# Half of one layer's fp32 down matmuls rewritten as three float32r products of high and low parts

## The chip, the cores and the metric

The kernel runs on one core of a Trainium2 chip. The metric is the device time of one execution in microseconds (us); the median of three runs stands for a kernel. Five engines work side by side, each through its own queue in order: TensorE (PE: matmuls, with the weight loads shown apart as PEld), VectorE (DVE), ScalarE (ACT), GpSimd (POOL) and SyncE (SP, which only issues transfers here). They are held together by semaphores that the kernel sets and waits on by hand.

## The reference

A grouped causal convolution of 7 taps over the sequence, followed by two wide two-layer networks in a row, on 8192 tokens of width 192 with a hidden width of 2048:

```python
def _attn_ref(x, weight):            # softmax over the taps, then a causal convolution of 7 taps
    out = np.einsum('hk,bskhg->bshg', w, x_unf)

def _moe_ref(x, w_in, w_out):        # layer 1
    h = x @ w_in
    g = h * (1.0 / (1.0 + np.exp(-1.702 * h)))
    return (g @ w_out).astype(np.float32)

def _moe2_ref(x, w_in, w_out, a, b): # layer 2
    h = x @ w_in
    P = a[0] + a[1] * h + a[2] * h2 + a[3] * h3
    Q = 1.0 + np.abs(b[0]) * np.abs(h) + np.abs(b[1]) * h2
    g = P / (Q + 1e-06)
    return (g @ w_out).astype(np.float32)
```

## The kernel before, in words

Tokens are handled in 16 tiles of 512 (`NT`), feature-major: the 192 features are 128 rows plus 64 rows, and the 2048 hidden features are 16 blocks of 128, taken two at a time as a "duo" (`DUOS` = 8 per tile, 128 in all). The program is one long software pipeline of steps, n = 8 i + s, where i is the tile of layer 1 and s = 0 to 7 the duo in it. Every engine has its own `step` function. The first three tiles and the last ones are written out, and the tiles between run in a loop of two.

What TensorE does in step n, in this order: transposes, in some steps (input tiles in s = 7 and 0 by `S_XT`, finished output tiles in s = 5 and 6 by `S_YT`, all through the one bank `turned`); `up` of layer 1 for duo n (8 float32r matmuls of 128x128 by 128x512: L267 to L270); `up` of layer 2 for duo n-10 (8 more); `up_rest` for both (L275, 64 rows, two at a time side by side); `down_b` of layer 2 for duo n-12 and of layer 1 for duo n-1 (L287, 64 columns each in fp32, the two layers side by side); then `down_a` of layer 1 for duo n-1 and `down_a` of layer 2 for duo n-12 (L281, 128 columns, fp32, two matmuls each, summed in the bank `acc_a` of its layer over the 16 blocks of a tile). In the trace each fp32 matmul stands as two records, each with its weight load.

The inputs of `up` are held as a float32r high part and a low part (value minus high part), and `up` sums three products for the first 128 rows. The down matmuls use plain fp32 `g` and `down`.

ACT in step n: for layer 2, once `h2_ready` says that `up_rest` is done, `t1` (L457), a square (L468) and an absolute value (L470, increments `h2_read`); then layer 1's Gelu of duo n (L475), which increments `g1_ready`; then what the step has besides: at s = 0 the high part of layer 2's input from `acc_a` (L479) and a copy of transposed input, at s = 7 another such copy (L433), at s = 5 and 6 copies of transposed output (L486, L488, which increment `y_ready`; TensorE's next transposes into `turned` wait for that), at s = 6 also the high parts of the next tile's convolution (L441 to L444); then L497 and L499, two squares that need `m` from POOL, and L504, the seed of a reciprocal.

POOL in step n: one product `m` (L729), which starts when L470 is done and on which L497 waits.

DVE in step n: at s = 0 the high and low part of 64 rows of layer 2's input (L612, L614), once layer 1's last `down_b` is done; then L619, L621, L622, L626 (needs L497), L630 (needs L499, writes layer 2's `g` and increments `g2_ready`, on which TensorE's `down_b` of the next step waits), at s = 0 also L633; L639 (needs L504); at s = 6 the low parts of the next tile (L596 to L601); and last the operations of the next tile's convolution, 21 in number, of which `CONV_AT` says how many go into which step: operations `CONV_AT[s]` to `CONV_AT[s+1]` stand at the end of step s. Most are `tap`s, alternately on 128x512 (`conv_a`) and on 128x256 (`conv_b`), L569 and L570.

Of the kernel before, what the change touches and what calls it, by code (L numbers as in the profile page):

```python
# [6 lines left out]
F32 = mybir.dt.float32  # L7
# [6 lines left out]
P = 128  # L14
NT = 512
# [35 lines left out]
def build_program(nc, x, weight, w_in1, w_out1, w_in2, w_out2, coef_a, coef_b, out):  # L51
# [15 lines left out]
    NX = 2 * taps + 7  # L67
    CONVOLVED = NX - 2

    CONV_AT = (0, 3, 7, 10, 13, 17, NX, NX, NX)  # L70
    CONV_AT_FIRST = (0, 0, 0, 0, 7, 14, NX, NX, NX)
    scale_c, b1, d1, b2, d2 = reciprocal_factors()
    root_c = scale_c ** 0.5
# [14 lines left out]
    with ctx:  # L88
        def sb(name, shape, dt=F32):
            return ctx.enter_context(nc.sbuf_tensor(name, shape, dt))  # L90
# [4 lines left out]
        def sem(name):  # L95
            return ctx.enter_context(nc.semaphore(name))
# [17 lines left out]
            l.acc_a = pb("acc_a" + n, [P, NT])  # L114


        up_b_lo = sb("up_b_lo", [P, FF], F32R)

        acc_b = pb("acc_b", [P, NT])
# [36 lines left out]
        ident_cleared = sem("ident_cleared"); ident_ready = sem("ident_ready")  # L156
        root_ready = sem("root_ready"); abs_ready = sem("abs_ready"); halo_cleared = sem("halo_cleared")
        setup_dve = sem("setup_dve"); setup_act = sem("setup_act")
        h1_ready = sem("h1_ready"); g1_ready = sem("g1_ready"); g1_used = sem("g1_used")
        acc1_b_done = sem("acc1_b_done"); x2_b_hi_done = sem("x2_b_hi_done")  # L160
        x2_hi_done = sem("x2_hi_done"); x2_lo_done = sem("x2_lo_done")
        h2_ready = sem("h2_ready"); h2_read = sem("h2_read"); t1_ready = sem("t1_ready")
# [97 lines left out]
        def _(pe):  # L260
# [16 lines left out]
            def down_a(l, d, slot):  # L277

                for k in range(2):
                    f = 2 * d + k  # L280
                    last = mm(l.acc_a[:], l.down[:, f, 0:P], l.g[:, slot, k, :], start=f == 0, stop=f == STEPS - 1)  # L281
                return last

            def down_b(l, d, slot, k):

                f = 2 * d + k
                return mm(acc_b[l.acc_row:l.acc_row + DB, :], l.down[:, f, P:D], l.g[:, slot, k, :],  # L287
                          start=f == 0, stop=f == STEPS - 1)
# [38 lines left out]
            def step(i, s, p):  # L327
# [65 lines left out]
                if live(v1):  # L393
                    if e1 == 0:
                        wait(pe, x2_hi_done, i)
                        wait(pe, x2_lo_done, 2 * i)
                    down_a(L1, e1, (s - LAG_DOWN1) % 2).then_inc(g1_used, 1)
                if live(v2):
                    down_a(L2, e2, (s - LAG_DOWN2) % 2).then_inc(g2_used, 1)

# [17 lines left out]
        def _(act):  # L418
# [40 lines left out]
            def step(i, s, p):  # L459
# [12 lines left out]
                if live(e):  # L472
                    act.wait_ge(h1_ready, e + 1)
                    wait(act, g1_used, e - 1)
                    fn(L1.g[:, (s - LAG_GELU) % 2, :, :], L1.h[:], ACT.Gelu_apprx_sigmoid).then_inc(g1_ready, 1)  # L475
                if s == S_X2 and tile_live(t):
                    act.wait_ge(g1_used, DUOS * i)
                    wait(act, h2_ready, DUOS * (t - 1))
# [49 lines left out]
            for i in range(FIRST):  # L528
                if i == 1:

                    act.wait_ge(root_ready, 1)
                    act.reg_load(scale_root, root[0:1, 1:2].bitcast(I32))
                    act.reg_load(scale_b0, par[0:1, 4:5].bitcast(I32))
                    act.reg_load(scale_a3, par[0:1, 3:4].bitcast(I32))
                for s in range(DUOS):
                    step(i, s, i % 2)
                    if i == 0 and s in S_WEIGHTS2:
                        weights_hi(L2, S_WEIGHTS2.index(s), stage2, w2_hi)
            with act.Fori(0, (LAST - FIRST) // 2) as j:
# [9 lines left out]
        def _(dve):  # L549
# [54 lines left out]
            def step(i, s, p, conv, at):  # L604
# [30 lines left out]
                if live(u):  # L635
                    dve.wait_ge(seed_ready, u + 1)
                    dve.wait_ge(t3_ready, u + 1)
                    wait(dve, g2_ready, u - 1)
                    stt(zu, tu, par[:, 0:1], seed, ALU.add, ALU.mult).then_inc(z1_ready, 1)  # L639
                if s == S_X1 and tile_live(i + 1):  # L640
                    split_x1(i + 1, 1 - p)
                for op in conv[at[s]:at[s + 1]]:
                    op().then_inc(conv_steps, 1)

            def tile_steps(i, p):
                conv = conv_ops(i + 1) if tile_live(i + 1) else []
                at = CONV_AT_FIRST if isinstance(i, int) and i == 0 else CONV_AT
                for s in range(DUOS):
                    step(i, s, p, conv, at)
# [123 lines left out]
```

## Time and profile before

| | us |
|---|---|
| runs (3) | 1369.91, 1370.47, 1372.64; median 1370.47 |
| the profiled execution | 1370.77, of which the span from first to last instruction is 1368.5 |
| TensorE busy in the span | 1321.6 (97%) |
| VectorE busy | 1110.2 (81%) |
| ScalarE busy | 966.7 (71%) |
| GpSimd busy | 322.6 (24%) |

Times in the rows are from the start of the span. "Idle before" in a row is how long the engine had been idle when the instruction began, and what ended that. A busy PE here says only that matmuls follow each other; their recorded ends are modelled, so the distance from one start to the next is the measure used below. A weight load begins when the matmul before it in the array begins, so that starts of loads tell starts of matmuls.

### The profile page before, as it was taken

To read this page: it belongs to the slowest core of one execution; us is meant where nothing else is said; L and a number is where in the kernel's file an instruction comes from. 1 tells how busy PE (TensorE), PEld (TensorE's weight loads), DVE (VectorE), ACT (ScalarE), POOL (GpSimd) and SP (SyncE) were. 2 spreads that over 40 slices of the span, in tenths; PEclk is the share of its full clock that TensorE was granted. 3 is DMA by queue.
4 is the path that set the end of the run, shared out by engine and by line. 5 is a ranking of instruction groups with operands and counts; after the bars stand their busy time and mean duration, and the time that the engine had idled before them with its cause. 6 is when DMAs were issued, how large, how long until landed. Compare 5 with 4: busy or idle time off the path is not lost. (4 is left out here: it accounts for less than half of the span.)

```text
span 1368.5 us, 14943 instructions
## 1 busy us (share of the span) xinstructions
PE 1321.6 (97%) x4800; PEld 698.8 (51%) x4800; DVE 1110.2 (81%) x1223; ACT 966.7 (71%) x1144; POOL 322.6 (24%) x148
## 2 busy tenths in 40 slices
PE   3999999999999999999999999999999999999885
PEld 2445555555555555555555555555555555555431
DVE  4339898888889888888888888888888888877894
ACT  4337777777777777777777777777777777777683
POOL 3202222222222222222222222222222222222222
PEclk9999999999999999999999999999999999999997
DMA  7100000000000000000000000000000000000000
GB/s 198 52 12 0 12 1 24 1 23 1 12 11 0 23 0 23 0 11 11 0 23 0 23 0 11 11 0 23 0 22 3 12 1 0 12 1 12 0 12 11
DMA packets 32884, 20.38 MB, mean 15 GB/s; under 512 B 10321, under 2 KB 30801, under 8 KB 32849
## 3 DMA queue, kind: packets, MB, share of 16 engines
q1 hardware_dynamic: 32372, 19.93, 5.2%
q8 instruction: 19, 0.31, 0.1%
q14 instruction: 16, 0.13, 0.0%
q10 hardware_dynamic: 477, 0.01, 0.0%
HBM read 13.64 MB, written 6.29 MB: 15 GB/s over the span
## 5 line engine op out<-in xcount | busy, mean ns | idle before, releaser
L729 POOL TENSOR_TENSOR work<-work 128x1024 f32<-128x1024 f32 x128 | 303.4, 2370 | 987.8 <-ACT work L470 936.9
L281 PE MATMUL acc_a<-g,down 128*128 128x512 f32 x1024 | 478.5, 608 | 0.0
L281 PEld LDWEIGHTS acc_a<-g,down 128*128 128x128 f32 x1024 | 183.9, 190 | 293.9 <-issue 293.9
L287 PE MATMUL acc_b<-g,down 128*64 128x512 f32 x1024 | 271.6, 607 | 13.9 <-DVE g L630 12.2
L619 DVE TENSOR_TENSOR work<-work,h 128x1024 f32<-128x1024 f32 x128 | 156.4, 1222 | 136.6 <-ACT work L470 135.8
L457 ACT ACTIVATE work<-h,par 128x1024 f32<-128x1024 f32 x128 | 142.7, 1115 | 171.7 <-PE h L275 170.7
L267 PE MATMUL h<-x_a_hi,up_a_hi 128*128 128x512 f32 x512 | 235.0, 459 | 22.3 <-DVE x_b L601 15.5
L497 ACT ACTIVATE work<-work 128x1024 f32<-128x1024 f32 x128 | 135.9, 1062 | 157.3 <-POOL work L729 156.9
L268 PE MATMUL h<-x_a_lo,up_a_hi 128*128 128x512 f32 x512 | 201.8, 394 | 0.0
L269 PE MATMUL h<-x_a_hi,up_a_lo 128*128 128x512 f32 x512 | 201.3, 393 | 0.0
L270 PE MATMUL h<-x_b,up_b_hi 128*128 128x512 f32 x512 | 200.4, 392 | 0.0
L621 DVE SCALAR_TENSOR_TENSOR work<-work,par,h 128x1024 f32<-128x1024 f32 x128 | 164.0, 1281 | 4.5
L630 DVE SCALAR_TENSOR_TENSOR g<-work 128x1024 f32<-128x1024 f32 x128 | 156.9, 1226 | 12.6 <-DVE work L626 1.9
L639 DVE SCALAR_TENSOR_TENSOR work<-work,par 128x1024 f32<-128x1024 f32 x128 | 163.7, 1279 | 1.1 <-ACT work L504 1.1
L626 DVE SCALAR_TENSOR_TENSOR work<-work 128x1024 f32<-128x1024 f32 x128 | 156.2, 1220 | 9.9 <-ACT work L497 9.9
L475 ACT ACTIVATE g<-h 128x1024 f32<-128x1024 f32 x128 | 132.5, 1035 | 37.4 <-PE h L275 37.4
L622 DVE SCALAR_TENSOR_TENSOR work<-work 128x1024 f32<-128x1024 f32 x128 | 156.2, 1220 | 0.0
L287 PEld LDWEIGHTS acc_b<-g,down 128*64 128x64 f32 x1024 | 68.6, 136 | 146.5 <-issue 124.8
L504 ACT ACTIVATE work<-work 128x1024 int32<-128x1024 int32 x128 | 133.6, 1044 | 2.9 <-DVE work L622 2.9
L499 ACT ACTIVATE work<-work 128x1024 f32<-128x1024 f32 x128 | 133.6, 1043 | 0.0
L470 ACT ACTIVATE work<-h 128x1024 f32<-128x1024 f32 x128 | 131.1, 1024 | 0.0
L468 ACT ACTIVATE work<-h 128x1024 f32<-128x1024 f32 x128 | 129.9, 1015 | 0.0
(80 smaller groups left out, 939.2 us busy)
## 6 DMA issues: line engine op xcount, KB each, us to landing
out<-y_out SPq DMA_DIRECT2D x16, 384.0 KB, 2.5
x_in_a<-in_x SPq DMA_DIRECT2D x16, 256.0 KB, 2.8
down<-in_moe_w_out SPq DMA_DIRECT2D x8, 384.0 KB, 6.6
x_in_b<-in_x SPq DMA_DIRECT2D x32, 64.0 KB, 2.5
work<-in_moe_w_in SPq DMA_DIRECT2D x8, 256.0 KB, 4.3
work<-in_moe_w_in SPq DMA_DIRECT2D x16, 128.0 KB, 4.7
wts<-in_weight ACTq DMA_DIRECT2D x2, 0.4 KB
wts<-in_weight SPq DMA_DIRECT2D x2, 1.3 KB
```

The costliest lines, as they stand in the source:

```text
L267: mm(h, l.up_a_hi[:, cols], l.x_a_hi[:, p, :], start=True, stop=False)
L268: mm(h, l.up_a_hi[:, cols], l.x_a_lo[:, p, :], start=False, stop=False)
L269: mm(h, l.up_a_lo[:, cols], l.x_a_hi[:, p, :], start=False, stop=False)
L270: mm(h, l.up_b_hi[:, cols], l.x_b[:, p, :], start=False, stop=False)
L281: last = mm(l.acc_a[:], l.down[:, f, 0:P], l.g[:, slot, k, :], start=f == 0, stop=f == STEPS - 1)
L287: return mm(acc_b[l.acc_row:l.acc_row + DB, :], l.down[:, f, P:D], l.g[:, slot, k, :], start=f == 0, stop=f == STEPS - 1)
L619: tt(tu, tu, h, ALU.mult).then_inc(t2_ready, 1)
L621: stt(tu, tu, par[:, 1:2], h, ALU.add, ALU.mult).then_inc(t3_ready, 1)
L622: stt(sk, ab, 1.0 + 1e-6, sk, ALU.add, ALU.add).then_inc(q_ready, 1)
L630: stt(gv, s2, d2, zv, ALU.add, ALU.mult).then_inc(g2_ready, 1)
L639: stt(zu, tu, par[:, 0:1], seed, ALU.add, ALU.mult).then_inc(z1_ready, 1)
L729: tt(m, sq[(s - LAG_RATIO) % 2], seed, ALU.mult).then_inc(m_ready, 1)
```

## The change

From duo 8 on (tile 1 and later), `down_a` of layer 1 becomes `down_a_split`: the first of its two blocks stays one fp32 matmul; the second is three float32r matmuls, high weights by high `g`, low weights by high `g`, high weights by low `g`. Tile 0 keeps the old form.

The parts come from new operations. ACT makes the high part of `g` (`g_hi`, 128x512) right behind the Gelu, and first waits for that Gelu to be complete. DVE makes the low part (`g_lo`) behind L639, once `g_hi` is there. TensorE waits for `g1_lo_ready` right ahead of `down_a_split`. The parts of the weights are made once: the high part by ACT at the end of step 6 of tile 0 (128x1024), the low part by DVE ahead of tile 1. `CONV_AT` goes from (0, 3, 7, 10, 13, 17, ...) to (0, 3, 8, 11, 14, 17, ...), which puts 5, 3, 3, 3 operations in steps 1 to 4 where 4, 3, 3, 4 stood.

```diff
-    CONV_AT = (0, 3, 7, 10, 13, 17, NX, NX, NX)
+    CONV_AT = (0, 3, 8, 11, 14, 17, NX, NX, NX)
...
+            def down_a_split(d, slot):
+
+                acc = L1.acc_a[:]
+                mm(acc, L1.down[:, 2 * d, 0:P], L1.g[:, slot, 0, :], start=d == 0, stop=False)
+                mm(acc, down_hi[:, d, :], g_hi[:, slot, :], start=False, stop=False)
+                mm(acc, down_lo[:, d, :], g_hi[:, slot, :], start=False, stop=False)
+                return mm(acc, down_hi[:, d, :], g_lo[:, slot, :], start=False, stop=d == DUOS - 1)
...
-                    down_a(L1, e1, (s - LAG_DOWN1) % 2).then_inc(g1_used, 1)
+                    if isinstance(v1, int) and v1 < DUOS:
+                        down_a(L1, e1, (s - LAG_DOWN1) % 2).then_inc(g1_used, 1)
+                    else:
+                        pe.wait_ge(g1_lo_ready, v1 - DUOS + 1)
+                        down_a_split(e1, (s - LAG_DOWN1) % 2).then_inc(g1_used, 1)
...
-                    fn(L1.g[:, (s - LAG_GELU) % 2, :, :], L1.h[:], ACT.Gelu_apprx_sigmoid).then_inc(g1_ready, 1)
+                    slot = (s - LAG_GELU) % 2
+                    fn(L1.g[:, slot, :, :], L1.h[:], ACT.Gelu_apprx_sigmoid).then_inc(g1_ready, 1)
+                    if not (isinstance(i, int) and i == 0):
+                        act.wait_ge(g1_ready, e + 1)
+                        fn(g_hi[:, slot, :], L1.g[:, slot, 1, :], ACT.Copy).then_inc(g1_hi_ready, 1)
...
+                    if i == 0 and s == DUOS - 2:
+                        fn(down_hi[:], L1.down[:, 1::2, 0:P], ACT.Copy).then_inc(down_hi_done, 1)
...
+                if live(n) and not (isinstance(i, int) and i == 0):
+                    slot = (s - LAG_GELU) % 2
+                    dve.wait_ge(g1_hi_ready, n - DUOS + 1)
+                    tt(g_lo[:, slot, :], L1.g[:, slot, 1, :], g_hi[:, slot, :].bitcast(F32), ALU.subtract)\
+                        .then_inc(g1_lo_ready, 1)
...
+                if isinstance(i, int) and i == 1:
+                    dve.wait_ge(down_hi_done, 1)
+                    tt(down_lo[:], L1.down[:, 1::2, 0:P], down_hi[:].bitcast(F32), ALU.subtract)
```

## Rows read from the trace of the kernel before

**Rows 1.** Page, part 1; and one tile by stretch: length, busy per engine, clock.

```profile
PE 1321.6 (97%) x4800; PEld 698.8 (51%) x4800; DVE 1110.2 (81%) x1223; ACT 966.7 (71%) x1144; POOL 322.6 (24%) x148
...
646.79:726.80 80.01, 80.01 (x301) 43.02 (x300) 68.86 (x76) 59.52 (x70) 18.94 (x8) 1.00 0.03 10
```

**Rows 2.** Timeline, PE: second and last of 16 float32r matmuls of one step.

```profile
703.58 0.39 PE L268 MATMUL h<-x_a_lo,up_a_hi 128*128 128x512 f32 x1
...
706.78 0.39 PE L270 MATMUL h<-x_b,up_b_hi 128*128 128x512 f32 x1
```

**Rows 3.** Timeline, weight loads: third and eighth of `down_a`, then the second of `up`.

```profile
710.16 0.19 PEld L281 LDWEIGHTS acc_a<-g,down 128*128 128x128 f32 x1 [0.24 <-issue]
...
712.31 0.19 PEld L281 LDWEIGHTS acc_a<-g,down 128*128 128x128 f32 x1 [0.24 <-issue]
...
713.16 0.19 PEld L268 LDWEIGHTS h<-x_a_lo,up_a_hi 128*128 128x128 f32 x1 [0.24 <-issue]
```

**Rows 4.** Timeline, PE: from `up_rest` to `down_b` to `down_a` in step 0.

```profile
707.10 0.73 PE L275 MATMUL h<-x_b,up_b_lo 64*128 64x512 f32 x4
707.76 1.94 PE L287 MATMUL acc_b<-g,down 128*64 128x512 f32 x8
709.63 3.70 PE L281 MATMUL acc_a<-g,down 128*128 128x512 f32 x8
```

**Rows 5.** Timeline, PE: `down_b` of steps 3, 6, 7 and 1.

```profile
657.28 1.94 PE L287 MATMUL acc_b<-g,down 128*64 128x512 f32 x8
...
687.48 1.94 PE L287 MATMUL acc_b<-g,down 128*64 128x512 f32 x8
...
697.72 1.94 PE L287 MATMUL acc_b<-g,down 128*64 128x512 f32 x8
...
717.66 1.94 PE L287 MATMUL acc_b<-g,down 128*64 128x512 f32 x8
```

**Rows 6.** Timeline, DVE: step 2, and the first operation of step 3.

```profile
650.63 1.22 DVE L619 TENSOR_TENSOR work<-work,h 128x1024 f32<-128x1024 f32 x1 [1.77 <-ACT work L470]
...
655.53 1.23 DVE L630 SCALAR_TENSOR_TENSOR g<-work 128x1024 f32<-128x1024 f32 x1
656.68 1.28 DVE L639 SCALAR_TENSOR_TENSOR work<-work,par 128x1024 f32<-128x1024 f32 x1
...
660.47 1.22 DVE L619 TENSOR_TENSOR work<-work,h 128x1024 f32<-128x1024 f32 x1 [0.79 <-ACT work L470]
```

**Rows 7.** Groups by line and form: the two kinds of convolution taps.

```profile
L570 DVE SCALAR_TENSOR_TENSOR conv_a<-xt_a,wts,conv_a 128x512 f32<-128x512 f32 x96 | 71.7, 747 | 0.0
L570 DVE SCALAR_TENSOR_TENSOR conv_b<-xt_b,wts,conv_b 128x256 f32<-128x256 f32 x96 | 46.1, 480 | 0.0
```

**Rows 8.** Waits (who for whom: us, times, longest); timeline, ACT and DVE, step 6.

```profile
ACT work L497 <- POOL work L729: 156.9, 112, 4.4
...
690.44 1.04 ACT L475 ACTIVATE g<-h 128x1024 f32<-128x1024 f32 x1
...
691.76 0.67 ACT L441 ACTIVATE x_a_hi<-conv_a 128x512 fp32r<-128x512 f32 x1
...
694.70 1.23 DVE L626 SCALAR_TENSOR_TENSOR work<-work 128x1024 f32<-128x1024 f32 x1 [0.37 <-ACT work L497]
...
696.02 1.23 DVE L630 SCALAR_TENSOR_TENSOR g<-work 128x1024 f32<-128x1024 f32 x1
```

**Rows 9.** Timeline, DVE, step 0, where layer 2's input is split.

```profile
709.84 0.69 DVE L612 CAST x_b<-acc_b 64x512 fp32r<-64x512 f32 x1 [1.62 <-PE acc_b L287]
...
716.29 1.23 DVE L630 SCALAR_TENSOR_TENSOR g<-work 128x1024 f32<-128x1024 f32 x1 [0.19 <-DVE work L626]
...
718.04 1.27 DVE L639 SCALAR_TENSOR_TENSOR work<-work,par 128x1024 f32<-128x1024 f32 x1
```

**Rows 10.** Timeline, ACT and PE: output copy of step 5, transposes of step 6.

```profile
681.44 0.31 ACT L488 ACTIVATE y_out<-turned 128x128 f32<-128x128 f32 x1
...
682.72 0.38 PE L307 MATMUL turned<-ident,y_a 128*128 128x128 f32 x2
```

More of the change, by code:

```diff
@@ L114, in build_program @@
             l.acc_a = pb("acc_a" + n, [P, NT])
+        down_hi = sb("down_hi", [P, DUOS, P], F32R)
+        down_lo = sb("down_lo", [P, DUOS, P], F32R)
+        g_hi = sb("g_hi", [P, 2, NT], F32R)
+        g_lo = sb("g_lo", [P, 2, NT], F32R)
         up_b_lo = sb("up_b_lo", [P, FF], F32R)
@@ L158, in build_program @@
         setup_dve = sem("setup_dve"); setup_act = sem("setup_act")
-        h1_ready = sem("h1_ready"); g1_ready = sem("g1_ready"); g1_used = sem("g1_used")
+        g1_hi_ready = sem("g1_hi_ready"); g1_lo_ready = sem("g1_lo_ready")
+        down_hi_done = sem("down_hi_done"); h1_ready = sem("h1_ready"); g1_ready = sem("g1_ready"); g1_used = sem("g1_used")
         acc1_b_done = sem("acc1_b_done"); x2_b_hi_done = sem("x2_b_hi_done")
```

## The prediction

> **What bounds the kernel now.** I read the busy shares first, then one tile as a stretch of its own, then the timeline of that tile engine by engine. TensorE is busy 97% of the span and 80.01 of 80.01 us in a tile from the middle, at a granted clock of 1.00 [rows 1]; so in the steady part it waits for nobody, and a microsecond less of matmuls is a microsecond less of time, unless a wait takes its place. The other thing to see is how near the waits are. DVE is busy 68.86 of those 80.01 us [rows 1], and the chain of a step closes on itself: `h2_ready`, three ACT operations, DVE from L619 to L630, and then `down_b` of the next step.
>
> **The saving.** In a stream of float32r matmuls 14 distances make 3.20 us, 0.229 each [rows 2]. Of the fp32 `down_a`, five records of load make 2.15 us, 0.43 each, and a matmul is two records: 0.86 us [rows 3]. Three products for one matmul save 0.86 - 0.69 = 0.17 us a step. It happens in the 120 steps that take duos 8 to 127: 20.4 us if nothing else moved.
>
> **Changing between the types.** The new order is fp32, float32r x3, fp32 in every step. From fp32 to float32r the trace shows no cost: from the load during the seventh record to that of the second `up` matmul there are 0.85 us for two fp32 records [rows 3]. From float32r back to fp32 it shows only a change that also changes the array's shape: two pairs in `up_rest` (0.46) take 0.66 [rows 4], 0.20 over. But from `down_b` to `down_a`, fp32 both, four pairs (1.72) take 1.87 [rows 4], 0.15 over, so the surplus goes with the shape and not with the type. I take 0 and keep 0 to 0.20 for the range; a gain is excluded, as the distance can't fall below the matmul's own. At 0.20 the saving of 0.17 turns into a loss of 0.03 a step.
>
> **What ACT gets.** One Copy of 128x512, 0.67 us like L441 [rows 8]. It waits for the Gelu's end, so it starts 1.04 us after the Gelu's start where the next operation now starts some 0.91 after, and what follows moves by about 0.17 + 0.58 = 0.75 us. In most steps it is covered: ACT waits there for POOL's `m`, 156.9 us in 112 steps, 1.4 each [rows 8]. In two kinds of step it isn't.
> Step 6: L441 to L444 already stand ahead of L497 and make L626 wait 0.37 us [rows 8]. L497 moves by the 0.75 and takes these with it: L626 to 695.45, L630 to 696.77, done at 698.00. TensorE wants to start `down_b` of step 7 at 697.72 [rows 5], 0.17 earlier after the change, and needs some 0.11 behind L630 (717.66 against 717.52 in step 0 leaves 0.14 [rows 5, 9]). So the distance from step 6 to step 7 grows from 10.24 to 10.64: +0.40.
> Steps 5 and 6 to the next transposes: L488 ends at 681.75, the transposes start at 682.72 [rows 10]. With 0.75 on one side, 0.17 on the other and about 0.2 for semaphore and load, they start at 682.7: the 0.17 of that step is lost (+0.17 - 0.17 = 0). In step 6 the same loss lies inside the wait above.
>
> **What DVE gets.** One subtraction of 128x512, 0.69 us like L612 [rows 9], which the 0.60 to 0.73 between such operations bracket. Who waits behind it: the convolution, then L619 of the next step. L619 had 0.79 us idle in step 3 [rows 6]; it loses 0.69 and 0.17 and gets back 0.27, because step 2 ends on two small taps and one large, not two large and one small (747 against 480 ns [rows 7]): 0.20 remain. By the same sum step 1 keeps about 0.3 and step 4 more. Step 3 is the tightest, about -0.05, and the chain can bear this: L630 ends at 656.76 and `down_b` started at 657.28 [rows 5, 6]; less 0.11 and 0.17 leaves 0.24. So in steps 1 to 4 the 0.17 stays a gain.
> Step 0 is another matter. L612 can start only behind layer 1's last `down_b`, and from there DVE is one unbroken row to L630, done at 717.52, against `down_b` at 717.66 [rows 5, 9]: this chain, 9.90 from `down_b` to `down_b` (707.76 to 717.66 [rows 4, 5]), is already at its limit, so TensorE's 0.17 is worth nothing here (0). Then L639 starts at 718.04 [rows 9], `g_lo` 1.19 later (as the convolution behind L639 in step 2), done at 719.92, seen at 720.03. TensorE would be at `down_a` 1.87 behind its `down_b` [rows 4], at 719.53: the new wait costs 0.50, and `down_a` of layer 2 queues behind it. For step 1 to 2: 0.50 - 0.17 = +0.33.
> Elsewhere `g_lo` is in time. In step 2 it starts at 656.68 + 1.19 and is done at 658.56; `down_a` came at 657.28 + 1.87 = 659.15 [rows 5, 6], now 0.17 earlier.
> Step 7: the low parts of the next tile stand behind `g_lo` of step 6 on DVE and push L619 of step 7. But TensorE has by then been held for the 0.40 and more of step 6, which is the cover. I take 0; without the cover step 7 to 0 would lose its 0.17, 2.4 us in all.
>
> **The sum.** A tile from 2 on: steps 2 to 3, 3 to 4, 4 to 5 and 7 to 0 give -0.17 each, 1 to 2 gives +0.33, 6 to 7 gives +0.40, the two others 0: +0.05 us. Fourteen such tiles: +0.7. The last has no next tile to split, so its +0.40 is -0.17: -0.6. Tile 1 has no layer 2 input to split and no output copies, but TensorE waits there for ACT and DVE in about three steps: 5 x -0.17 = -0.9. The weights' parts (one ACT operation of about 1.04 us, one of DVE of 1.2) fall where both engines wait for matmuls: 0; uncovered they would cost 2.3. No DMA is added and no queue of SP or POOL is touched. Sum: about -0.8 us on the profiled execution's 1370.77, 0.3 above the median of the runs. From the median of 1370.47: 1369.7, say 1370.
>
> **The rivals.**
> A, the forecast: the waits eat what the products save. 1366 to 1374. Chance 0.39.
> B, faster: the new waits are shorter than walked, because the two late chains (L497 in step 6, `g_lo` in step 0) each find some tenths, say the Copy pushes ACT by 0.5 rather than 0.75. For it: the large waits are only 0.40 and 0.50 wide, each the difference of two long sums. Against: both chains are read off rows that already touch. Half of the waits gone, 0.45 a tile and the 0.17 at the transposes, is 14 x 0.6 = 8: 1362; all gone 1350. Chance 0.24.
> C, slower: float32r to fp32 costs time inside a step. Price up to 0.20, and it decides from about 0.05. In the steps bound by ACT or DVE part is hidden: per tile 0.20 x 5 in the free ones and little in the others, 14 x 1.05 + 1 = 16: 1386; at 0.10, 1378. For it: in this trace such a change never comes without a surplus. Against: the surplus is as large where the type stays. Chance 0.19.
> D, slower: DVE becomes the bound in steps 2 to 4 (0.20, -0.05, and the cover of 0.24). It decides when `g_lo` with its waits takes 0.25 more than 0.69; then the four free steps of a tile lose their 0.17: 14 x 0.7 = 10, 1380. Against: DVE subtractions of this size take 0.69 [rows 9]. Chance 0.16.
> E, slower: every one of the three products shows its own weight load instead of hiding it behind the matmul before. A load takes 0.19 [rows 3], so the three would take 1.26, 0.40 more than the fp32 matmul: 120 x 0.40 = 48, 1418. Against: 16 matmuls with 16 loads go at 0.229 each [rows 2]. Chance 0.02. The Trainium skill, "TensorE: Matmul & The Clock Gate", Part 3, The mechanism, states that a weight load overlaps matmuls in flight only when its row group differs, which would be this case. The trace doesn't agree with it: full-height loads follow each other at 0.229 us.
>
> **How the numbers follow.** What a measurement can tell from no change here is about 0.2%, 2.7 us: faster means below 1367.7, slower above 1373.2. A holds 0.25 within and 0.07 on each side; B 0.20 below and 0.04 within; C 0.05 within and 0.14 above; D 0.03 within and 0.13 above; E 0.02 above. Faster 0.27, same 0.37, slower 0.36. Likeliest 1370, its own range 1366 to 1374. The range that leaves out 2 in 10 runs from 1361 (half of the new waits) to 1383 (C at about two thirds, D whole).
>
> **What would show each step.** Right: a step of 9.66 where 9.83 stood in steps 2 to 4; 10.64 from step 6 to 7 with TensorE waiting there for L630; L626 in step 6 idle by about 1.1; a wait of 0.5 ahead of L281 in step 1 ended by the new subtraction; `down_b` to `down_b` still 9.90 from 0 to 1; a tile of 80.06. Wrong: more than 0.43 from the third product to the second record of the fp32 matmul behind it (C); L619 in steps 3 and 4 without idle time and later than L470 (D); products over 0.24 apart (E); a tile well under 79.5 (B).

## The result, and the profile of the changed kernel

The changed kernel takes 1400.1 us (median of 4 runs, 1397.0 to 1407.1) against 1370.2 of the kernel before on the same chip: a ratio of 1.0218, interval 1.0198 to 1.0239. The forecast was 1370 with a range up to 1383. The profiled execution took 1399.75 us, its span 1397.5 us, 29.0 more than before at the same mean clock (0.993).

Lines of the kernel after that answer to lines before: `down_a` L281 is L287 (layer 2, and all of tile 0) and L293 to L296 (layer 1, split); `down_b` L287 is L301; L267 is L273; DVE's L601, L619, L626, L630, L639 are L625, L643, L650, L654, L663; ACT's L470, L497, L511 are L488, L519, L533; POOL's product L729 is L761. New are ACT's copy into `g_hi` (L497) and DVE's subtraction into `g_lo` (L667).

The page's part 1, and two stretches of the windows view (length, busy time of PE, PEld, DVE, ACT, POOL with counts, clock, DMA): a whole tile from `down_b` of step 0 to the next, and its last step, 7.

```profile
PE 1313.7 (94%) x4920; PEld 721.4 (52%) x4920; DVE 1221.3 (87%) x1344; ACT 1047.7 (75%) x1265; POOL 324.3 (23%) x148
...
644.89:726.54 81.65, 79.37 (x309) 44.40 (x309) 75.95 (x84) 64.79 (x79) 19.03 (x8) 1.00 0.03 10
715.00:726.54 11.54, 10.37 (x40) 5.58 (x40) 11.32 (x11) 8.33 (x10) 2.37 (x1) 1.00 0.13 35
```

TensorE did get less work: 1313.7 us busy against 1321.6 [rows 1]. But the tile is 81.65 long where it was 80.01 [rows 1], and TensorE now stands idle for 2.28 of it, half of that in step 7 alone. In that step DVE is busy 11.32 of 11.54 us.

From `down_b` to the next `down_b`, in us, each read off the timeline of TensorE in one tile from the middle (of the middle row only those that the prediction gave; the others by its terms):

```
step          0-1    1-2    2-3    3-4    4-5    5-6    6-7    7-0     sum
before        9.90   9.80   9.83   9.86  10.17  10.17  10.24  10.04   80.01
forecast      9.90  10.13   9.66   9.69  10.00  10.17  10.64   9.87   80.06
after         9.91  10.10   9.66   9.87   9.98   9.99  10.60  11.54   81.65
```

Seven of the eight distances are within 0.18 of the forecast, and those seven together within 0.08. All of the rest is in the last, 7 to 0: 1.67 too long. The timeline of DVE there, then POOL, then TensorE (start, us, engine, line, operation, output<-input, idle before it and what ended it):

```profile
714.77 1.28 DVE L663 SCALAR_TENSOR_TENSOR work<-work,par 128x1024 f32<-128x1024 f32 x1
715.96 0.68 DVE L667 TENSOR_TENSOR g_lo<-g,g_hi 128x512 fp32r<-128x512 f32 x1
716.56 0.69 DVE L620 TENSOR_TENSOR x_a_lo<-conv_a,x_a_hi 128x512 fp32r<-128x512 f32 x1
717.28 0.42 DVE L622 TENSOR_TENSOR x_b<-conv_b,x_b 64x256 fp32r<-64x256 f32 x1
717.73 2.60 DVE L625 TENSOR_TENSOR x_b<-conv_b,x_b 64x256 fp32r<-64x256 f32 x1
720.36 1.22 DVE L643 TENSOR_TENSOR work<-work,h 128x1024 f32<-128x1024 f32 x1
```

```profile
717.67 2.37 POOL L761 TENSOR_TENSOR work<-work 128x1024 f32<-128x1024 f32 x1 [7.74 <-ACT work L488]
```

```profile
722.95 0.50 PE L273 MATMUL h<-x_a_hi,up_a_hi 128*128 128x512 f32 x1 [0.39 <-DVE work L645]
...
726.54 1.94 PE L301 MATMUL acc_b<-g,down 128*64 128x512 f32 x8 [0.78 <-DVE g L654]
```

L622 and L625 are the same operation on the same size, one right behind the other. One takes 0.42 us, the other 2.60. Nothing in the row says that L625 waited: it counts as busy. Only a look across at POOL shows what is special, a product of 2.37 us that began 0.06 ahead of L625 and ended at 720.04, after which L625 needed another 0.29. It is no accident of one tile. Durations of that line between 300 and 1100 us, after and then before (times: shortest, median, longest, in ns):

```profile
L625 DVE TENSOR_TENSOR x_b<-conv_b,x_b x10: 2596/2601/2601, 309.5 to 1044.3; 64x256 fp32r<-64x256 f32 x10
```

```profile
L601 DVE TENSOR_TENSOR x_b<-conv_b,x_b x10: 422/423/423, 379.5 to 1099.6; 64x256 fp32r<-64x256 f32 x10
```

And before, in the same place:

```profile
699.07 0.42 DVE L598 TENSOR_TENSOR x_b<-conv_b,x_b 64x256 fp32r<-64x256 f32 x1
699.52 0.42 DVE L601 TENSOR_TENSOR x_b<-conv_b,x_b 64x256 fp32r<-64x256 f32 x1
700.90 1.22 DVE L619 TENSOR_TENSOR work<-work,h 128x1024 f32<-128x1024 f32 x1 [0.96 <-ACT work L470]
```

```profile
700.88 2.37 POOL L729 TENSOR_TENSOR work<-work 128x1024 f32<-128x1024 f32 x1 [7.87 <-ACT work L470]
```

There the last low part began 1.36 ahead of POOL's product and was long done. `g_lo` and the lateness of step 6 have moved it across the start of the product. In the whole trace 17 operations of DVE are held like this one, past the end of a product of POOL: a low part in each of tiles 1 to 14 and three taps in tile 1. Before the change none is.

**The 29.0 us.** Read off the first `CAST` of each tile (149.54 to 1189.32 us before, 157.03 to 1218.65 after): tiles 2 to 14 make 1061.6 us where they made 1039.8, +21.8, that is 1.68 each. Tile 1 makes +5.85 (78.31 against 72.46); four operations of DVE are held in it, the first three of them taps of the convolution. One, as DVE's timeline and POOL's show it:

```profile
111.29 0.48 DVE L594 SCALAR_TENSOR_TENSOR conv_b<-xt_b,wts,conv_b 128x256 f32<-128x256 f32 x1
111.69 2.86 DVE L594 SCALAR_TENSOR_TENSOR conv_a<-xt_a,wts,conv_a 128x512 f32<-128x512 f32 x1
```

```profile
111.36 2.63 POOL L761 TENSOR_TENSOR work<-work 128x1024 f32<-128x1024 f32 x1 [6.14 <-ACT work L488]
```

A tap of this form takes 747 ns otherwise [rows 7]. What is ahead of tile 1 adds 1.6, in tile 0, which the change hardly touches and whose first `CAST` comes at 75.8 to 79.1 us from kernel to kernel, in no order that follows the edits; the end gives back 0.3.

### The profile page after: what moved, and what is told of

It reads as the page before. It is cut to its first block and busy times, and to the rows that moved or that the text cites. A ratio compares the mean times of both kernels' runs of the same rounds, so it can differ in the third digit from the quotient of the medians.

```text
span 1397.5 us, 15455 instructions
## 1 busy us (share of the span) xinstructions
PE 1313.7 (94%) x4920; PEld 721.4 (52%) x4920; DVE 1221.3 (87%) x1344; ACT 1047.7 (75%) x1265; POOL 324.3 (23%) x148
## 5 line engine op out<-in xcount | busy, mean ns | idle before, releaser
L761 POOL TENSOR_TENSOR work<-work 128x1024 f32<-128x1024 f32 x128 | 305.1, 2383 | 1013.5 <-ACT work L488 962.5
L301 PE MATMUL acc_b<-g,down 128*64 128x512 f32 x1024 | 271.5, 606 | 38.0 <-DVE g L654 34.2
L273 PE MATMUL h<-x_a_hi,up_a_hi 128*128 128x512 f32 x512 | 236.2, 461 | 29.6 <-DVE x_b L625 15.2
L287 PE MATMUL acc_a<-g,down 128*128 128x512 f32 x544 | 259.4, 600 | 0.0
L643 DVE TENSOR_TENSOR work<-work,h 128x1024 f32<-128x1024 f32 x128 | 156.3, 1221 | 61.1 <-ACT work L488 58.8
L519 ACT ACTIVATE work<-work 128x1024 f32<-128x1024 f32 x128 | 135.8, 1061 | 89.8 <-POOL work L761 89.3
L650 DVE SCALAR_TENSOR_TENSOR work<-work 128x1024 f32<-128x1024 f32 x128 | 156.2, 1220 | 19.0 <-ACT work L519 18.9
L654 DVE SCALAR_TENSOR_TENSOR g<-work 128x1024 f32<-128x1024 f32 x128 | 156.9, 1226 | 12.6 <-DVE work L650 1.9
L645 DVE SCALAR_TENSOR_TENSOR work<-work,par,h 128x1024 f32<-128x1024 f32 x128 | 164.0, 1281 | 4.5
L663 DVE SCALAR_TENSOR_TENSOR work<-work,par 128x1024 f32<-128x1024 f32 x128 | 163.8, 1279 | 1.1 <-ACT work L526 1.1
L526 ACT ACTIVATE work<-work 128x1024 int32<-128x1024 int32 x128 | 134.2, 1048 | 40.3 <-DVE work L646 40.3
L301 PEld LDWEIGHTS acc_b<-g,down 128*64 128x64 f32 x1024 | 70.6, 136 | 171.3 <-issue 135.4
L287 PEld LDWEIGHTS acc_a<-g,down 128*128 128x128 f32 x544 | 102.1, 190 | 93.8 <-issue 83.2
L293 PE MATMUL acc_a<-g,down 128*128 128x512 f32 x240 | 134.9, 644 | 5.5 <-DVE g_lo L667 5.5
L273 PEld LDWEIGHTS h<-x_a_hi,up_a_hi 128*128 128x128 f32 x512 | 97.1, 190 | 75.7 <-issue 38.2
```

The lines of the kernel that those rows point to most:

```text
L273: mm(h, l.up_a_hi[:, cols], l.x_a_hi[:, p, :], start=True, stop=False)
L643: tt(tu, tu, h, ALU.mult).then_inc(t2_ready, 1)
L645: stt(tu, tu, par[:, 1:2], h, ALU.add, ALU.mult).then_inc(t3_ready, 1)
L650: stt(zv, s1, scale_c * d1, zv, ALU.add, ALU.mult).then_inc(z2_ready, 1)
L654: stt(gv, s2, d2, zv, ALU.add, ALU.mult).then_inc(g2_ready, 1)
L761: tt(m, sq[(s - LAG_RATIO) % 2], seed, ALU.mult).then_inc(m_ready, 1)
```

## The experiments

**Theory P (port):** a DVE operation that reads two inputs from SBUF and begins while POOL's product runs is held until the product ends. The three low parts of the next tile's input read two each (`conv_b` and `x_b`), L643 and L645 read `h`, which is in PSUM. **Rival Q (queue):** DVE simply has too much to do in steps 6 and 7, with `g_lo`, and the long record is how that looks. **Rival C** of the prediction: the matmuls themselves lost time at the change of type. **Rival S (spread):** the new `CONV_AT` put taps where they do harm. **Rival W (wait),** named in two of the expectations: the loss lies in TensorE's new waits for DVE.

**1. The matmuls alone.** The split matmuls of after, with operands prepared once: neither `g_hi` nor `g_lo` is computed in a step, so the products of the second block of layer 1 read the same operands in every step.

```diff
+                for slot in range(2):       # once, at the end of tile 0, and likewise g_lo on DVE
+                    act.wait_ge(g1_ready, 7)
+                    fn(g_hi[:, slot, :], L1.g[:, 0, 1, :], ACT.Copy).then_inc(g1_hi_ready, 1)
...
-                        pe.wait_ge(g1_lo_ready, v1 - DUOS + 1)
+                        if isinstance(v1, int) and v1 == DUOS:
+                            pe.wait_ge(g1_lo_ready, 2)
```

> Only TensorE's part: the three float32r products take the place of the fp32 matmul as in the change, but their g operands are written once ahead of tile 1 (the sums are wrong in layer 1 for it), so ACT and DVE do no work per step and TensorE doesn't wait. Theory P (the loss is a DVE subtraction that is held for the length of POOL's product): 120 steps less 0.17 us, 1350. Rival C (changing between fp32 and float32r costs up to 0.20 a step): 1370 or above. Rival W (the loss lies in the new waits of TensorE for DVE): 1350 too.

Measured: 1360.1 us, ratio 0.9937 (0.9918 to 0.9955). A tile is 79.0 and 79.4 by turns; six steps lost 0.14 to 0.19 each. So C falls: the products work as costed and the change of type is free. But the saving is half of the 20 us that were expected. Two steps gave nothing: 0 to 1, which the prediction had named (its chain through DVE is at the limit), and 3 to 4, which it had not. There TensorE's weight load waits for ACT:

```profile
660.05 0.20 PEld L301 LDWEIGHTS acc_b<-g,down 128*64 128x64 f32 x4 [0.57 <-ACT y_a L531]
```

The same wait stands in the waits view of the kernel before from 300 to 1100 us (in all, times, longest), small enough to be passed over, and in the timeline of after:

```profile
PEld acc_b L287 <- ACT y_a L511: 3.5, 9, 0.4
```

```profile
684.43 0.20 PEld L301 LDWEIGHTS acc_b<-g,down 128*64 128x64 f32 x4 [0.58 <-ACT y_a L533]
```

And 0 to 1 is 10.29 instead of 9.91 in every second tile, where the loop of two tiles comes round. Why is not shown. The row of DVE there says that its `CAST` began only 2.47 us after TensorE's `down_b`, for 2.08 in the tiles between.

**2. The side work alone.** ACT's copies and DVE's subtractions of after, but `down_a` in fp32 as before. Since TensorE no longer waits for `g_lo`, ACT's Gelu does, for the one of two steps back; the waits view shows no time lost by it.

```diff
-                        pe.wait_ge(g1_lo_ready, v1 - DUOS + 1)
-                        down_a_split(e1, (s - LAG_DOWN1) % 2).then_inc(g1_used, 1)
+                        down_a(L1, e1, (s - LAG_DOWN1) % 2).then_inc(g1_used, 1)
...
+                    wait(act, g1_lo_ready, e - 1 - DUOS)
```

> Only ACT's and DVE's part: high and low part of g are made in each step as in the change, the matmuls stay fp32 as before and TensorE waits for neither. Theory P: the third low-part subtraction of step 6 takes 2.6 us in most tiles, step 7 to 0 of TensorE is over 11 us; 1395 to 1402. Rival W (TensorE's wait for the low part is the loss): at most 1374. Rival C: at most 1374.

Measured: 1383.5 us, ratio 1.0093 (1.0073 to 1.0113), 11.5 us short of what P had said, and 9.5 above what W had allowed. The reason is in one pair of rows. The fp32 steps are 0.17 longer, which would make POOL's product come later, and the last low part gets in 0.07 ahead of it:

```profile
710.89 0.42 DVE L625 TENSOR_TENSOR x_b<-conv_b,x_b 64x256 fp32r<-64x256 f32 x1
```

```profile
710.96 2.58 POOL L761 TENSOR_TENSOR work<-work 128x1024 f32<-128x1024 f32 x1 [7.87 <-ACT work L487]
```

DVE's operation has its usual 0.42, and now it is POOL's that is longer: 2.58 instead of 2.37. A tile takes 80.39, +0.36, all of it in step 6 to 7 as forecast for ACT's copy (10.60). Held operations appear only in tile 1 and once at the end; tile 1 costs +5.8. P's mechanism stands, but that expectation had overlooked that which side of the product the operation falls on is itself a result of the change.

**3. POOL waits once a tile.** After, with one wait more: POOL's product of step 7 starts behind the third low part. DVE's work is the same.

```diff
                     wait(pool, s2_ready, v)
+                    if s == S_X1 + 1 and tile_live(i + 1):
+                        pool.wait_ge(x1_lo_done, 3 * (i + 2))
```

> The change, and in step 7 of each tile POOL waits with its product until the three low-part subtractions of step 6 are done (about 0.5 us later than it would start). Theory P: the 2.60 us subtraction is 0.42 again, step 7 to 0 is 9.9 where it was 11.5, a tile 80.0 where it was 81.65: 1400 less 12 x 1.65 and a little in tile 1, 1378 to 1381. Rival Q (DVE's queue is too full by the added subtraction in steps 6 and 7, whatever POOL does): 1397 or above, as POOL's delay can only add.

Measured: 1372.8 us (10 runs), ratio 1.0018 (1.0007 to 1.0029). This one wait takes away 27 of the 30 us, more than the 19 to 22 expected, and the step 7 to 0 is 9.85. The lines of it, in a steady tile:

```profile
702.66 0.42 DVE L622 TENSOR_TENSOR x_b<-conv_b,x_b 64x256 fp32r<-64x256 f32 x1
703.11 0.42 DVE L625 TENSOR_TENSOR x_b<-conv_b,x_b 64x256 fp32r<-64x256 f32 x1
703.57 1.22 DVE L643 TENSOR_TENSOR work<-work,h 128x1024 f32<-128x1024 f32 x1
```

```profile
703.62 2.37 POOL L763 TENSOR_TENSOR work<-work 128x1024 f32<-128x1024 f32 x1 [8.29 <-DVE x_b L625]
```

L643 runs in the midst of the product and takes its 1.22. Q falls: no operation was removed from DVE, POOL was only made to wait, and the time is back. W falls with it, since TensorE's new waits all stand. Of the 26.9 us by which the last `CAST` comes earlier (1272.12 for 1298.99), 22.2 are tiles 2 to 14, 1.8 tile 1, and 2.9 lie in tile 0, which this wait doesn't explain. The tile is 79.97, against 80.06 by the prediction's walk; what is left over the forecast is tile 1 (76.56 against 72.46 before), where two taps and a copy of 128x6 elements (L597) are still held.

**4. The old spread.** After with `CONV_AT` as before.

```diff
-    CONV_AT = (0, 3, 8, 11, 14, 17, NX, NX, NX)
+    CONV_AT = (0, 3, 7, 10, 13, 17, NX, NX, NX)
```

> The change with the convolution spread as before (4, 3, 3, 4 operations in steps 1 to 4). Theory P: in step 4 DVE now ends at about the time at which POOL starts, by the sum 10.0 of 10.0 us, so a tap is held in it in some or all tiles: 1400 to 1425. Rival Q: a fuller step 4 costs its own tenths, 14 x 0.3: 1400 to 1405. If the new spread does nothing, 1400.

Measured: 1400.8 us, ratio 1.0230 (1.0210 to 1.0249), the same as after; a tile is 81.66, and L625 takes 2.61 to 2.63 in tiles 2 to 13. The spread does neither harm nor good: S falls.

**5 and 6. The kernel before with spare work.** Nothing of the change at all: two, or three, subtractions of 128x512 that nobody reads, ahead of the low parts in step 6, 0.60 each.

```diff
                 if s == S_X1 and tile_live(i + 1):
+                    for q in range(2):      # 3 in the other kernel
+                        tt(spare[:, q, :], L1.x_a_hi[:, p, :].bitcast(F32), L1.x_a_hi[:, p, :].bitcast(F32), ALU.subtract)
                     split_x1(i + 1, 1 - p)
```

> The kernel before, with two spare subtractions of 128x512 on DVE in step 6 ahead of the low parts of the next tile; nothing reads them. Both shift those low parts by 1.2 us: the last one then starts at about 0.15 us before POOL's product of step 7. Theory P (one that starts before POOL's product runs in 0.42, one that starts within it is held to its end): 0.42, and the time within 1368 to 1373, as the 1.2 us lie in DVE's idle time. Rival Q (DVE's fuller queue costs its own length): 14 x 0.3 or more, 1375 and up.

> The kernel before with three spare subtractions, 1.8 us: the last low part would start 0.45 us behind the start of POOL's product. Theory P: it, or the one ahead of it, takes 2.1 to 2.6 us; L619 of step 7 is 2.4 us late, a tile some 1.9 longer: 1394 to 1400. Rival Q: only 0.6 us more than with two, L619 at most 0.95 late: 1370 to 1380.

Measured: with two 1372.4 us, ratio 1.0007 (0.9994 to 1.0019); with three 1401.0 us, ratio 1.0224 (1.0197 to 1.0251). The third subtraction, 0.6 us a tile, costs 28.6 us. With two, the last low part of a steady tile begins 0.15 ahead of the product, with three it begins 0.45 behind it:

```profile
700.83 0.42 DVE L602 TENSOR_TENSOR x_b<-conv_b,x_b 64x256 fp32r<-64x256 f32 x1
```

```profile
716.66 2.47 DVE L602 TENSOR_TENSOR x_b<-conv_b,x_b 64x256 fp32r<-64x256 f32 x1
```

This is the cleanest of the tests: the loss of the change is had without the change, and it comes as a step, not in proportion.

These seven kernels on one scale, by the start of the last low part less the start of POOL's product in a steady tile, with the durations of both, all read off the timelines:

```
                          start, us    last low part, us    POOL's product, us
before                      -1.36        0.42                 2.37
3 POOL waits                -0.51        0.42                 2.37
5 two spare                 -0.15        0.42                 2.50
2 side work alone           -0.07        0.42                 2.58
4 old spread                +0.04        2.61                 2.37
after                       +0.06        2.60                 2.37
6 three spare               +0.45        2.47                 2.63
```

Where the low part is first and still running, the product is the longer one. In experiment 6 both are: the low part ahead of the last one (0.42 long) and the product start at the same 716.21, the product takes 0.26 more than its 2.37, and the last low part is held to that end.

**7. The high part later.** Experiment 3, and in steps 5 and 6 (`S_YT`) ACT's copy stands behind the seed, L526, instead of right behind the Gelu.

```diff
+                    if not (isinstance(i, int) and i == 0) and s not in S_YT:
+                        high_part()
...
+                if live(e) and not (isinstance(i, int) and i == 0) and s in S_YT:
+                    high_part()
```

> The kernel of the third experiment (the change, and POOL waits once a tile), and in steps 5 and 6 ACT makes the high part of g behind the seed (L504 of before) instead of behind the Gelu. If the 10.60 us from step 6 to 7 come from the Copy ahead of L497, they are 10.07 now: 14 x 0.53 less than 1372.8, 1365 to 1366. If not: 1372 to 1374.

Measured: 1368.3 us (10 runs), ratio 0.9990 (0.9973 to 1.0006), 2 us above what was expected. Step 6 to 7 went from 10.60 to 10.10, as expected; but 7 to 0 is 9.96 and 10.09 by turns instead of 9.85, because TensorE's transposes now wait for ACT's copy of the next tile's input (4.3 us in 7 tiles by the waits view, 1.7 in experiment 3). So the forecast's term for ACT's copy is real, 0.5 a tile when undone by itself; part of it comes back as another wait.

**8. All of it.** Experiment 7, with `g_lo` in step 0 ahead of L663, and tile 1's convolution packed into its step 1.

```diff
+                if split and s == S_X2:
+                    low_part()
...
+    CONV_AT_SECOND = (0, 3, NX, NX, NX, NX, NX, NX, NX)
```

> As the run before, and DVE makes the low part of g in step 0 ahead of L639 instead of behind it, and in tile 1 the whole convolution stands in step 1, where DVE is idle, so that no tap of it runs into POOL's product. From the 1365.5 of that run: step 1 to 2 at 9.66 instead of 10.10, 14 x 0.44 = 6; tile 1 with 73 instead of 76.6 us, 3.5: 1355 to 1357. If TensorE's wait for the low part in step 0 isn't what makes 10.10: 1361 or above.

Measured: 1360.2 us, ratio 0.9920 (0.9891 to 0.9948), 3 us above what was expected. Step 1 to 2 is 9.66 where it was 10.10: the term for `g_lo` behind L663 in step 0 is real too, 0.44. Tile 1 takes 71.64, against 76.57 in experiment 7 and 78.31 in after, and no operation of DVE is held in it.

**9. The copy later in three steps.** Experiment 8 with the copy late in steps 5, 6 and 7, to give the transposes back their time.

```diff
-                    if not (isinstance(i, int) and i == 0) and s not in S_YT:
+                    if not (isinstance(i, int) and i == 0) and s not in (5, 6, 7):
...
-                if live(e) and not (isinstance(i, int) and i == 0) and s in S_YT:
+                if live(e) and not (isinstance(i, int) and i == 0) and s in (5, 6, 7):
```

> The kernel of the eighth run, and ACT makes the high part of g late in step 7 too. There TensorE's transposes of step 0 waited for the copy of transposed input (L433 of before), which stands behind the Copy: step 7 to 0 at 9.86 instead of 9.98 and 10.10, 14 x 0.18: 2.5 us less than 1360.2, 1357 to 1358.5. If the wait there has another cause: 1360 again.

Measured: 1378.6 us, ratio 1.0051 (1.0031 to 1.0071), a miss by 20 us. Step 7 to 0 is 9.86, as expected. But in four tiles of the profile, each 83.8 to 83.9 long, an operation far from the low parts is held, DVE's two rows and POOL's:

```profile
397.36 0.17 DVE L590 COPY xt_b<-xt_b 64x6 f32<-64x6 f32 x1
397.56 2.23 DVE L602 TENSOR_SCALAR halo_a<-xt_a 128x6 f32 x1
```

```profile
397.37 2.38 POOL L773 TENSOR_TENSOR work<-work 128x1024 f32<-128x1024 f32 x1 [7.11 <-ACT work L489]
```

128x6 elements, 2.23 us. The lateness that this leaves makes the first tap of the next step start inside the next product (408.73, 2.71 us), and that one the next (420.25, 2.59 us): a chain of three. It happens in every second tile only, those at the loop's turn, where step 0 to 1 takes 10.2 instead of 9.9. In experiment 8 that step took 9.91 in every tile, and no such chain stood in its trace.

**10. The order without POOL's wait.** Experiment 9 less the wait of experiment 3.

```diff
-                    if s == S_X1 + 1 and tile_live(i + 1):
-                        pool.wait_ge(x1_lo_done, 3 * (i + 2))
```

> The ninth run's kernel without POOL's wait. Theory P: with the high part late in step 6 the last low part starts some 0.7 us ahead of POOL's product by itself, so no subtraction of 2.1 us or more in tiles 2 to 13 and the same time as the ninth run within 2 us. If the wait is still needed: 14 x 1.65 more.

Measured: 1364.6 us (6 runs, 1362.8 to 1373.8), ratio 0.9944 (0.9927 to 0.9960), where the time of experiment 9 (1378.6) had been expected. The last low part is 0.60 ahead of the product without any wait, so the order alone cures step 6. The profiled execution (1373.8) has three chains like those of experiment 9. That the number of chains differs from run to run would explain the width of 11 us, and the distance to experiment 9; there is a trace of one execution only, so this is not shown.

**11. Kinds of inputs.** The kernel before with one spare operation of 128x512 in the midst of POOL's product in each of steps 2, 3 and 4: two inputs in SBUF; one in SBUF and one in PSUM; one input in SBUF with a constant.

```diff
+                    if s == 2:
+                        tt(spare[:, 0, :], L1.x_a_hi[:, p, :].bitcast(F32), L1.x_a_lo[:, p, :].bitcast(F32), ALU.add)
+                    if s == 3:
+                        tt(spare[:, 1, :], L1.x_a_hi[:, p, :].bitcast(F32), h[:, 0, :], ALU.add)
+                    if s == 4:
+                        ts(spare[:, 2, :], L1.x_a_hi[:, p, :].bitcast(F32), 1.0, None, ALU.mult)
```

> The kernel before with one spare DVE operation of 128x512 a step directly behind L619, so that it is issued 1.2 us after POOL's product began: in step 2 with two inputs from SBUF, in step 3 with one from SBUF and one from PSUM, in step 4 with a single input from SBUF (times a constant). Theory P in its narrow form (two SBUF inputs are what collides): some 1.8, 0.69 and 0.3 to 0.5 us recorded. If every DVE operation but the ones with PSUM collides, step 4's is longer than 1.4 too. If it is a matter of the place and not of the inputs, all three are short or all long.

Measured, durations of the three (shortest, median, longest, in ns):

```profile
L622 DVE TENSOR_TENSOR spare<-x_a_hi,x_a_lo x10: 1740/1744/1798, 338.8 to 1085.6; 128x512 f32<-128x512 f32 x10
L624 DVE TENSOR_TENSOR spare<-x_a_hi,h x10: 677/681/682, 349.2 to 1096.1; 128x512 f32<-128x512 f32 x10
L626 DVE TENSOR_SCALAR spare<-x_a_hi x9: 1473/1480/1483, 359.6 to 1023.5; 128x512 f32<-128x512 f32 x9
```

The first, and the POOL products beside the first and the third:

```profile
338.75 1.74 DVE L622 TENSOR_TENSOR spare<-x_a_hi,x_a_lo 128x512 f32<-128x512 f32 x1
```

```profile
337.59 2.36 POOL L736 TENSOR_TENSOR work<-work 128x1024 f32<-128x1024 f32 x1 [7.51 <-ACT work L471]
...
358.39 2.36 POOL L736 TENSOR_TENSOR work<-work 128x1024 f32<-128x1024 f32 x1 [7.97 <-ACT work L471]
```

The first began 1.16 into the product, ended at 340.49, 0.54 behind the product's end at 339.95. The one with an input in PSUM has its 0.68. Two inputs in SBUF were expected to be held; that one input with a constant is held as well was not. (A `TENSOR_SCALAR` of the same size, L569, takes 0.48 in the kernel before.) P has to be put more widely: it is not only the second input. The one run of this kernel took 1413.9 us; the spare work is in it, and a tap that it pushed into the product of step 5 in every tile (2.58 for 0.48), so this number isn't used.

**12. The best order.** Experiment 10, with the three opening operations of the convolution one step later, away from the product that caught them in experiments 9 and 10.

```diff
-    CONV_AT = (0, 3, 8, 11, 14, 17, NX, NX, NX)
+    CONV_AT = (0, 0, 8, 11, 14, 17, NX, NX, NX)
```

> The tenth run's kernel, and the three short DVE operations on xt_a and xt_b that open a tile's convolution stand at the end of step 1 instead of step 0, where three to four times per execution one of them ran into POOL's product and pushed a tap of each of the next two steps into it. Theory P: no DVE operation of 2.1 us or more is left in tiles 2 to 14, every tile 79.0 to 79.3 us, the spread of the runs small: 1356 to 1359. If something else opens the chain: again 83.9 in some tiles, 1364 or above.

Measured: 1358.3 us (5 runs, 1356.7 to 1361.1), ratio 0.9910 (0.9892 to 0.9927). No operation of DVE is held in any tile, tiles 2 to 14 take 78.6 to 79.5, and the page says

```profile
PE 1302.4 (96%) x4920; PEld 721.5 (53%) x4920; DVE 1184.8 (87%) x1344; ACT 1038.2 (77%) x1265; POOL 325.5 (24%) x148
```

DVE has as many operations as in the changed kernel (1344) and is busy 36.5 us less: that is what the holding had put into its busy time. This version is faster than both kernels, by 12 us than the one before, with every product and every split of the change in it: the same work gives 1400.1 us in one order and 1358.3 in another. It is also as fast as the matmuls alone in experiment 1 (1360.1).

The two engines still meet. In nine tiles a tap of step 1 is running when POOL's product begins, and there it is the product that is longer, 2.55 to 2.63. It costs nothing that shows, as it falls on the side where there is time, but the margin is a few tenths:

```profile
644.00 0.75 DVE L599 SCALAR_TENSOR_TENSOR conv_a<-xt_a,wts,conv_a 128x512 f32<-128x512 f32 x1
```

```profile
644.45 2.55 POOL L771 TENSOR_TENSOR work<-work 128x1024 f32<-128x1024 f32 x1 [7.54 <-ACT work L489]
```

## Why the prediction was wrong

**The step that failed.** "Step 7: the low parts of the next tile stand behind g_lo of step 6 on DVE and push L619 of step 7. [...] I take 0; without the cover step 7 to 0 would lose its 0.17, 2.4 us in all." The push was seen and its cover was right by the queues: with POOL made to wait the step is 9.85 (experiment 3), for a forecast of 9.87. What was missing is that the pushed operation is not of a fixed length. It fell behind the start of POOL's product and became 2.18 longer, of which the step could absorb 0.51 (11.54 - 9.87 = 1.67).

The prediction's own numbers contain the meeting. It had L630 of step 6 at 696.77 for 696.02, 0.75 later, and `g_lo` of 0.69 behind it; together they move the last low part from 699.52 to 700.96. POOL's product starts at 700.88 in the rows above, and nothing in the walk moved it by much. The measured start of the low part against POOL's went from -1.36 to +0.06, a shift of 1.42, for 1.44 by those two terms (0.81 came from the lateness of L654 against the product and 0.61 from `g_lo`). So the position that the walk implies is right to within a few hundredths, and its meaning was not seen: POOL was taken for an idle neighbour (24% busy [rows 1]) that can only be waited for through a semaphore. A crossing of two engines that the trace of before doesn't show was an unknown cost, and belonged in the range with the length of the product as its bound: by an estimate from these rows 14 tiles by up to 2.37 us are 33, and 1403 would have been its upper end.

The Trainium skill, "SBUF — State Buffer", Who interferes with whom, states the rule: VectorE and GpSimd share one pair of ports as an exclusive lock for a whole instruction, and the one that issues first blocks the other. It applies it to a VectorE instruction with two SBUF inputs against a GpSimd one that reads SBUF, and to one in a 2-port mode, which it says `tensor_scalar` can enter. The traces here agree in both directions, 2.60 us for 0.42 when DVE comes second, and 2.58 for 2.37 when POOL does, and the held `TENSOR_SCALAR` of experiment 11 (1.48) fits its second case, though no trace tells the mode. It is a rule that spoke against this change and was not weighed.

**The other steps.**
- Three products for one fp32 matmul, 0.17 saved: right. The third product comes 0.22 behind the second (rows below), and steps without another bound are 0.17 shorter (9.66 for 9.83).
- Change of type taken as 0: right. Between the third product (718.28) and the fp32 matmul behind it (718.52) lie 0.24, and the free steps are shorter by the whole 0.17. Rival C is wrong with it, and by the distances of the products so is E; with E goes the rule of "TensorE: Matmul & The Clock Gate", Part 3, The mechanism (the Trainium skill), which the trace contradicts here as it did before, with 0.22 and 0.24 from one full-height product to the next, each with its load of 0.19.

```profile
718.06 0.39 PE L295 MATMUL acc_a<-g_hi,down_lo 128*128 128x512 f32 x1
718.28 0.40 PE L296 MATMUL acc_a<-g_lo,down_hi 128*128 128x512 f32 x1
718.52 1.88 PE L287 MATMUL acc_a<-g,down 128*128 128x512 f32 x4
```

The starts of the weight loads say the same for the way in: the second record of the fp32 matmul starts at 717.40, the three products at 717.83, 718.06 and about 718.29, so that the way in costs the record's own 0.43, and the three products 0.69 up to 718.52.

```profile
717.40 0.19 PEld L294 LDWEIGHTS acc_a<-g_hi,down_hi 128*128 128x128 f32 x1 [0.24 <-issue]
717.83 0.19 PEld L295 LDWEIGHTS acc_a<-g_hi,down_lo 128*128 128x128 f32 x1 [0.24 <-issue]
718.06 0.19 PEld L296 LDWEIGHTS acc_a<-g_lo,down_hi 128*128 128x128 f32 x1
```

The prediction's own sign for C, "more than 0.43 from the third product to the second record of the fp32 matmul behind it", was set wrong: without any surplus that distance is 0.23 + 0.43 = 0.66, and 0.67 is measured (the next load starts at 718.95). It is no sign of C.

- ACT's copy in step 6, +0.40 by 10.64: 10.60, with L650 idle 1.06 for a forecast of about 1.1 (the copy moved it by 0.69, for 0.75). Right.

```profile
712.31 1.23 DVE L650 SCALAR_TENSOR_TENSOR work<-work 128x1024 f32<-128x1024 f32 x1 [1.06 <-ACT work L519]
```

- `g_lo` late in step 0, step 1 to 2 at 10.13: 10.10, and TensorE waits where it was said to, by 0.37 us for the 0.50 that were worked out. Right.

```profile
738.75 1.12 PE L293 MATMUL acc_a<-g,down 128*128 128x512 f32 x2 [0.37 <-DVE g_lo L667]
```

- Step 0 to 1 at its limit: right (9.91). Steps 3 to 4: mis-sized, -0.17 forecast and +0.01 measured, as the wait for `y_a` was already at its limit. Steps 5 to 6: mis-sized the other way, 0 forecast and -0.18 measured; the transposes came in time. The two cancel, which is luck.
- Tile 1: -0.9 forecast, +5.85 measured, the same failure as in step 7. Its taps meet POOL's product; in experiments 8, 9, 10 and 12, where they are packed elsewhere and nothing is held in tile 1, it takes 71.6, 0.8 less than before, close to the -0.9 of the forecast.
- Rival D (DVE as the bound) came nearest in place, but its mechanism, a `g_lo` longer than 0.69 in steps 2 to 4, is not what happened: `g_lo` takes 0.68. Rival B, half of the waits gone and 1362, is near what experiments 8 and 12 reach when they are taken away by hand: 1360 and 1358.
- The weights' parts, taken as 0, were not tested by themselves.

What stays open: whether the number of chains in experiment 10 is what makes its runs differ, why a step at the loop's turn is 0.2 to 0.4 us longer in some of the kernels, and what sets the length of tile 0.

## What to carry to other kernels

When a change moves an operation in time on VectorE, look across at GpSimd: measure how far the operation is from the start of GpSimd's long one, and price the far side of that start with the whole length of the GpSimd operation. An operation that is several times longer than its twins on the same line, with no idle time ahead of it, may be waiting although its row says busy. Where a margin of a few tenths decides, change the order of the work, so that the meeting falls on the harmless side, before concluding that the change itself costs too much. Then look at every other operation near a start of GpSimd's: in experiment 9 a cure worth 0.1 to 0.2 us a tile opened chains that made the kernel 18 us slower.

## What the runs showed of the hardware that was not expected

- A VectorE operation that starts while GpSimd's 128x1024 product runs is held to its end: 2.60 for 0.42 us (64x256, two SBUF inputs), 2.86 for 0.75 (a tap of 128x512), 2.23 for 128x6 elements with one input and constants, 1.74 for 0.68 and, with a single input, 1.48 (128x512). With an input in PSUM nothing is held: 0.68 (experiment 11), and 1.22 and 1.28 for L643 and L645 throughout. Over all fourteen traces, leaving out what begins within 0.2 us of the product's end, 2771 VectorE operations with an input in PSUM begin inside such a product, and each takes its usual time within 0.02 us.
- Which one comes first decides, within 0.1 us: 0.07 ahead costs VectorE nothing and GpSimd 0.21, 0.04 behind costs VectorE 2.19. Experiment 6 has the like 28.6 us from 0.6 us more work a tile.
- Held operations breed others: one late by 2 us pushes the next into the next product, three in a row in experiment 9.
